# Attention by scan and two expert layers: two vector sums given to GpSimd, and VectorE's dependent neighbours taken apart

### What does this kernel compute?

```python
mag = np.sqrt(a_re * a_re + a_im * a_im)
scale = np.minimum(mag, 0.999) / (mag + 1e-06)
a_re_n, a_im_n = (a_re * scale, a_im * scale)
for t in range(S):
    ar, ai = (a_re_n[:, :, t, :, None], a_im_n[:, :, t, :, None])
    new_re = ar * S_re - ai * S_im
    new_im = ar * S_im + ai * S_re
    kv = np.einsum('bhd,bhe->bhde', k[:, :, t], v[:, :, t])
    S_re, S_im = (new_re + kv, new_im)
    y[:, :, t] = np.einsum('bhd,bhde->bhe', q[:, :, t], S_re)
```

### What was edited?

- GpSimd gets the half sums of the phase (`half_sums`) for units 1 to 15 and the sum of squares (`sums`) for units 2 to 15. The half sums wait for the phase's product, the sum of squares also for the update of level 2. Unit 0 and unit 1's sum of squares stay on VectorE. GpSimd's list gets one configuration instruction ahead of its first sum, which stood ahead of the dense part before.
- ScalarE squares the decays of unit t + 2 in stage t, not those of t + 3, and `squares(2)` ahead of the loop goes. It copies and widens the decay before it takes the angle.
- On VectorE, `half_angle` is split in `scaled_half` and `times_im`, with `decay` before and `double(t, 1)` between them; `magnitude` in `less_squared`, `over_root` and `whole_magnitude`, with `double(t, 5)` and `update(t, 5)` between. The first odd queries come behind the first even scores. Level 1's update comes ahead of its masked copy, and the phase before that copy too.
- TensorE makes the scores of level 1's update (`scores(t, 2)`) before the increments, not behind them.

```diff
--- before.py
+++ after.py
@@ -177,7 +177,7 @@
 
         names = """const_in bias_set v_zeroed r_zeroed a_in0 a_in1 kq_in0 kq_in1 v_in0 v_in1 x_out0 x_out1
             squared rooted z_done h_done angle n_done cs_done turn_out r_twice r_wide y_out act_step
-            summed den_done r_done half_done phase_in phi_done rotated updated evacuated states dve_step
+            summed phase_set den_done r_done half_done phase_in phi_done rotated updated evacuated states dve_step
             scored last_out turned inc_done y_filled tri_set zeros_set zeros_out
             w_high w_low xin_in0 xin_in1 tr_filled xh_done xl_done
             scored_head updated_head
@@ -467,7 +467,6 @@
                 rows_out("q", QT[0], 0, f)
             sides(1)
             reciprocals(1)
-            squares(2)
             for t in STAGES[2:]:
                 for g in both:
                     if live(t - 1):
@@ -477,12 +476,13 @@
                         (share_of_sum, share_of_magnitude)[g](t + 1)
                 if live(t + 1):
                     act.preload_act_table_set("trig_and_small")
-                    angle(t + 1)
                     repeat_decay(t + 1)
                 if live(t - 1):
                     if t == 1:
                         act.wait_ge(s["r_zeroed"], 1)
                     decay_wide(t - 1)
+                if live(t + 1):
+                    angle(t + 1)
                 if t == LAST:
                     weights_high(0, 14)
                 if t == LAST + 1:
@@ -494,8 +494,8 @@
                         act.wait_ge(s["updated"], update_no(t - 1, 2))
                     for f in range(4):
                         rows_out("r", RT[(t + 1) % 2], t + 1, f)
-                if live(t + 3):
-                    squares(t + 3)
+                if live(t + 2):
+                    squares(t + 2)
                 if live(t + 2):
                     sides(t + 2)
                 if live(t + 1):
@@ -538,6 +538,24 @@
             pool.tensor_copy(tri_b[:, 0, :], upto)
             pool.tensor_copy(tri_b[:, 1, :], tri[:, 1, :]).then_inc(s["tri_set"], 1)
 
+            def half_sums(u):
+                S = by_chunk(sg)
+                pool.wait_ge(s["phase_set"], u)
+                pool.wait_ge(s["turned"], fill_no["phase", u - 1, 1] + 1)
+                pool.tensor_tensor(pt, S[:, :, 0:4:2], S[:, :, 1:4:2], ALU.add).then_inc(s["phase_in"], 1)
+
+            def sums(u):
+                pool.wait_ge(s["squared"], u + 1)
+                pool.wait_ge(s["den_done"], u)
+                pool.tensor_tensor(m2, sx, sy, ALU.add).then_inc(s["summed"], 1)
+
+            for t in STAGES[2:]:
+                if live(t + 1):
+                    half_sums(t + 1)
+                if live(t + 2):
+                    pool.wait_ge(s["updated"], update_no(t, 4))
+                    sums(t + 2)
+
         @block.vector
         def _(dve):
             tt, stt = dve.tensor_tensor, dve.scalar_tensor_tensor
@@ -574,6 +592,20 @@
                     dve.wait_ge(s["abs_set"], 1)
                 tt(of_head(den, h), m, of_head(ax[u % 2], h), ALU.add).then_inc(first_of("den_done", h), 1)
 
+            def less_squared(u):
+                dve.wait_ge(s["rooted"], u + 1)
+                parts_done.append(step(tt(c0, m2, s2, ALU.subtract)))
+
+            def over_root():
+                settle(parts_done[-1])
+                parts_done.append(step(tt(c0, c0, w0, ALU.mult)))
+
+            def whole_magnitude(u):
+                settle(parts_done[-1])
+                step(stt(out=mag, in0=c0, scalar=0.5, in1=s0, op0=ALU.mult, op1=ALU.add))
+                settle()
+                tt(den, mag, ax[u % 2], ALU.add).then_inc(s["den_done"], 1)
+
             def residue(u, h=None):
                 dve.wait_ge(first_of("z_done", h), u + 1)
                 residue_done.append(step(tt(of_head(z1, h), of_head(den, h), of_head(z0, h), ALU.mult)))
@@ -585,6 +617,14 @@
                 settle()
                 tt(of_head(tn, h), z, of_head(raw["im"][u % 2][:, :], h), ALU.mult).then_inc(first_of("half_done", h), 1)
 
+            def scaled_half(u):
+                settle(residue_done[-1])
+                half_scaled.append(step(stt(out=z1, in0=z1, scalar=-2.0, in1=z0, op0=ALU.add, op1=ALU.mult)))
+
+            def times_im(u):
+                settle(half_scaled[-1])
+                tt(tn, z1, raw["im"][u % 2][:, :], ALU.mult).then_inc(s["half_done"], 1)
+
             def decay(u):
                 dve.wait_ge(s["h_done"], u + 1)
                 stt(out=rr[:, :, 0, :], in0=by_token(mag), scalar=0.999, in1=by_token(hh), op0=ALU.min, op1=ALU.mult).then_inc(s["r_done"], 1)
@@ -593,7 +633,10 @@
                 if u == 0 and h == 0:
                     dve.wait_ge(s["side_set"], 2)
                 dve.wait_ge(first_of("angle", h), u + 1)
-                turned_done.append(step(tt(of_head(sg, h), of_head(side, h), of_head(al, h), ALU.mult)))
+                if u:
+                    tt(sg, side, al, ALU.mult).then_inc(s["phase_set"], 1)
+                else:
+                    turned_done.append(step(tt(of_head(sg, h), of_head(side, h), of_head(al, h), ALU.mult)))
 
             def half_sums(u, h=None):
                 heads = slice(0, 2) if h is None else slice(h, h + 1)
@@ -635,7 +678,7 @@
                 dve.wait_ge(s["scored"], score_no(u, 0) + 1)
                 tt(pairs(K, 1, 0), pairs(K, 1, 0), pairs(R, 1, 1), ALU.mult).then_inc(s["updated"], 1)
 
-            e_done, residue_done, turned_done = {}, [], []
+            e_done, residue_done, turned_done, half_scaled, parts_done = {}, [], [], [], []
 
             def double(u, l):
                 a = flat(RT[u % 2]) if l == 0 else flat(E[l])
@@ -757,8 +800,8 @@
                     first_keys(t)
                     double(t, 0)
                     first_queries(t, 0)
+                    first_scores(t, 0)
                     first_queries(t, 1)
-                    first_scores(t, 0)
                     first_scores(t, 1)
                 if t == LAST:
 
@@ -786,17 +829,18 @@
                     continue
                 if A2:
                     residue(t + 1)
-                    half_angle(t + 1)
                     decay(t + 1)
-                if t == 0:
-                    sums(2)
+                    scaled_half(t + 1)
                 if L:
                     double(t, 1)
-                    level_scores(t, 1)
+                if A2:
+                    times_im(t + 1)
+                if L:
                     update(t, 1)
                 if A2:
                     phase(t + 1)
-                    half_sums(t + 1)
+                if L:
+                    level_scores(t, 1)
                 if Y:
                     states(t - 1, 0)
                 if L:
@@ -818,12 +862,15 @@
                     double(t, 4)
                     update(t, 4)
                 if A1:
-                    magnitude(t + 2)
+                    less_squared(t + 2)
                 if L:
                     double(t, 5)
+                if A1:
+                    over_root()
+                if L:
                     update(t, 5)
-                if live(t + 3):
-                    sums(t + 3)
+                if A1:
+                    whole_magnitude(t + 2)
 
         @block.tensor
         def _(pe):
@@ -984,11 +1031,11 @@
                     spare_early(t, 2 if t < LAST else 1)
                 if t == LAST:
                     last_scores(2)
+                elif L:
+                    pe.wait_ge(s["updated"], update_no(t, 2))
+                    scores(t, 2)
                 if Y:
                     increments(t - 1)
-                if L and t < LAST:
-                    pe.wait_ge(s["updated"], update_no(t, 2))
-                    scores(t, 2)
                 if t == 0:
                     spare_early(t, 12)
                 if t == LAST:
```

### What did one profiled run look like?

One profiled execution on the slowest core, in us unless ns is written; L12 is line 12 of the kernel. 1 busy time (PEld: TensorE's weight loads), 2 busy tenths in 40 slices (PEclk: granted clock), 3 DMA queues, 4 the chain that ended last, 5 costly groups with the idle time before them and its releaser, 6 DMA issues.

```text
span 1303.2 us, 28918 instructions
## 1 busy us (share of the span) xinstructions
PE 1239.5 (95%) x12184; PEld 1082.7 (83%) x12184; DVE 709.6 (54%) x1037; ACT 661.0 (51%) x1236; POOL 177.4 (14%) x163
## 2 busy tenths in 40 slices
PE   6899999999999999999999999999999999999997
PEld 5788888888888888888888888888887899999996
DVE  6999999999999987512112111121123533344442
ACT  8888888888888856122221212212222444444443
POOL 1000000000000000111231412314134111111111
PEclk9999999999999998999999999999999999999999
DMA  7125666655565435300020100000003333344443
GB/s 139 38 56 154 168 185 185 186 157 153 165 167 156 130 104 201 133 25 1 7 44 1 42 8 7 19 1 25 1 7 91 90 113 121 139 140 137 137 143 118
DMA packets 198690, 126.85 MB, mean 97 GB/s; under 512 B 159388, under 2 KB 178627, under 8 KB 198576
## 3 DMA queue, kind: packets, MB, share of 16 engines
q1 hardware_dynamic: 192656, 115.43, 30.3%
q0 software_dynamic: 4352, 9.47, 2.0%
q10 hardware_dynamic: 1568, 0.30, 0.1%
HBM read 73.04 MB, written 53.70 MB: 97 GB/s over the span
## 4 chain that ended last, share of the span: by engine, by line
PE 59%; DMA 0%; issue 0%; POOL 0%; ACT 0%; DVE 0%; POOLq 0%; ACTq 0%
PE m_a L1558 12%; PE m_x L1572 12%; PE m_b L1558 11%; PE e_y L1705 10%; PE e_h L1696 10%; PE m_tr L1593 1%; PE e_tr L1666 1%; PE m_tr L1586 1%; PE m_tr L1579 1%; PE m_x L1671 0%; PE m_a L1603 0%; DMA xs_scratch<-x2s,pos 0%; DMA xe<-xs_scratch 0%; POOL xs_scratch L1351 0%; PE e_tr L1680 0%
## 5 line engine op out<-in xcount | busy, mean ns | idle before, releaser
L1464 DVE TENSOR_TENSOR pr<-asb,m_b 128x512 f32<-128x512 f32 x72 | 49.6, 688 | 333.4 <-ACT asb L1274 333.4
L1274 ACT COPY asb<-m_a 128x512 f32<-128x512 f32 x72 | 42.3, 588 | 345.1 <-PE m_b L1558 345.1
L901 PE MATMUL score<-QK 96*64 96x32 f32 x5376 | 183.7, 225 | 12.3 <-DVE QK L636 4.8
L901 PEld LDWEIGHTS score<-QK 96*64 96x64 f32 x5376 | 171.6, 139 | 27.2 <-DVE QK L636 8.0
L1363 POOL TENSOR_TENSOR pl<-pr,ph 128x512 fp32r<-128x512 f32 x71 | 91.4, 1288 | 332.5 <-ACT ph L1280 332.5
L666 DVE TENSOR_TENSOR QK<-QK,E 96x1536 f32<-96x1536 f32 x75 | 131.6, 1755 | 2.4 <-PE score L901 2.4
L1527 DVE SCALAR_TENSOR_TENSOR hl<-e_h,hh 128x512 fp32r<-128x512 f32 x64 | 44.3, 692 | 147.7 <-ACT hh L1317 147.7
L1696 PE MATMUL e_h<-xeh,early 128*128 128x512 f32 x384 | 119.8, 390 | 0.2 <-DVE xel L1518 0.2
L861 PE MATMUL turn<-msk,arena 128*96 128x128 f32 x576 | 85.4, 283 | 25.0 <-ACT QK L389 12.6
L861 PEld LDWEIGHTS turn<-msk,arena 128*96 128x96 f32 x576 | 56.2, 126 | 43.4 <-ACT QK L389 19.3
L1572 PE MATMUL m_x<-ph,WH 128*128 128x512 f32 x216 | 88.3, 409 | 0.6 <-POOL pl L1363 0.6
(11 more groups left out here) (245 smaller groups left out, 2844.4 us busy)
## 6 DMA issues: line engine op xcount, KB each, us to landing
xs_scratch<-zeros SPq DMA_DIRECT2D x12, 3072.0 KB, 11.3
raw<-w SPq DMA_DIRECT2D x19, 1536.0 KB, 6.9
xe<-xs_scratch SPq DMA_DIRECT2D x8, 768.0 KB
arena<-a_re SPq DMA_DIRECT2D x32, 144.0 KB, 2.7
arena<-k SPq DMA_DIRECT2D x32, 144.0 KB, 2.8
arena<-q SPq DMA_DIRECT2D x32, 144.0 KB, 3.0
vB<-v SPq DMA_DIRECT2D x64, 72.0 KB, 2.7
x_scratch<-y_sb SPq DMA_DIRECT2D x32, 144.0 KB, 2.9
```

Source lines behind the costliest of these rows:

```text
L901: last = pe.matmul(score[n % 2][CH * g:CH * g + CH, a * HALF:(a + 1) * HALF], KT[i][0:R2, h, c * CH:(c + 1) * CH], x, start=True, stop=True)
L1274: act.copy(asb[:, n % 2, :], ap_[n % 2][:, 0:TW]).then_inc(s["a_out"], 1)
L1464: dve.tensor_tensor(pr[:, n % 2, :], asb[:, n % 2, :], bp_[n % 2][:, 0:TW], ALU.mult).then_inc(s["prod_done"], 1)
```

### How long did it take before?

| | |
|---|---|
| three runs | 1306.67, 1304.51, 1306.30 us; median 1306.3 |
| profiled execution | 1304.98 us, of which the span of the trace is 1303.2 |
| attention | to 516 us |
| dense layer | 516 to about 1000 us |
| experts | the rest |
| busy over the span | PE 1239.5 us (95%), DVE 709.6 (54%), ACT 661.0 (51%), POOL 177.4 (14%) |

### What happened to the run time?

New time over old: 0.9933, so faster.

| | before | changed |
|---|---|---|
| median of 10 runs | 1306.4 us (1304.5 to 1308.1) | 1297.5 us (1293.5 to 1302.4) |
| ratio | | 0.9933 [0.9918, 0.9948] |
| profiled execution | 1304.98 us | 1296.41 us, span 1294.6 |
| VectorE, GpSimd busy | 709.6 us, 177.4 us | 690.3 us (1008 instructions), 206.0 us |
| stage 7, F to F | 29.90 us | 29.02 us |

Faster, as forecast, by 8.9 us, 0.7%, where about 12 were worked out. F and R are, as in the prediction, the first update of the keys (now L679) and the phase's reduction (now L650).

A forecast was written before the change was run, and what follows sets the result against it. VectorE's list bounds F to R, a ScalarE and TensorE chain R to F; stages 1 to 12 give -9.5, stages 0, 13, 14 -0.9, -0.68, -0.73: together -11.8 from 1305.8, 1294.0 us, range 1291 to 1297.

The forecast's parts named there:

- F to R on VectorE alone: VectorE's own list from first keys' update to phase reduction: shrinks from 16.83 to 16.10 us a stage.
- the half angle's separation: VectorE, F to R, residue chain split up: one of two dependence penalties of 0.11 us goes.
- The phase without a dependent follower: VectorE, F to R: L596 loses its dependent follower, spacing 0.78 to 0.67 us, saving 0.11 us.
- the separation of residue and decay: VectorE, F to R, residue chain split up: two 0.11 us penalties go, together 0.23 us with rounding.
- separating dependent neighbours buys nothing: Rival: VectorE flushes between any two instructions, so 0.45 us a stage stays; 1300 us; chance 0.06.
- R to F, 12.96: Phase reduction to first keys: ScalarE and TensorE's chain sets a floor of 12.96 us, against 13.07 before.
- GpSimd's reads: GpSimd's SBUF reads hold VectorE's small doubling behind the second scan: 0.05 us charged, bounds 0 and 0.25.
- The chain behind VectorE: F to R through TensorE and ScalarE: R possible at F + 15.87, VectorE ready at 16.15, slack 0.28 us.
- the rival: The chain takes over: phases or rows come 0.65 us later, 0.4 us a stage lost; 1299.6 us; chance 0.10.
- Stage 0: First stage, without scans: waits on phases and wide update shrink, 0.8 us plus 0.1 between R and F; -0.9.
- waits for the half angle 0.8 us longer: SP's queue, before loading decays now wanted a stage later: priced at nothing.
- The last stage, "0": Stage 15 and the second part's start wait on weights loaded from stage 14's rotation and move with it: 0.

The follow-up runs named there:

- f2_sum_behind_reduction: c2_fill_ahead with only the sum of squares back on VectorE, behind the reduction and the next level's wide update, ahead of the rotation: 1293.6 us.
- e1_half_angle_whole: c2_fill_ahead with the half angle's last product again right behind the scaling step it reads: 1293.0 us.
- d1_residue_whole: c2_fill_ahead with residue, scaled half and half angle in a row and the decay last: 1302.4 us.
- d2_magnitude_whole: c2_fill_ahead with the magnitude's four steps in a row ahead of level 5's doubling and update: 1292.0 us.
- d3_sums_beside_rotation: c2_fill_ahead with GpSimd's sum of squares waiting for the update of level 3, not level 2, so it stands beside the rotation: 1448.2 us.
- c2_fill_ahead: Changed kernel, with the final register load asserted, and SyncE's zero fill issued ahead of the decays' load instead of behind it: 1291.5 us.
- the control: Changed kernel with only one register load at the end of SyncE's list asserted instead of assumed, no work moved: 1295.9 us.
- c4_sums_on_vector: Changed kernel, with the final register load asserted, and both sums back on VectorE, sum of squares ahead of the phase reduction, new order kept: 1306.9 us.

### Why was the prediction right, and where it was off?

**F to R on VectorE alone, 16.10, with GpSimd's hold 16.15.** Measured 16.08 to 16.10, and 16.04 without the hold (f2_sum_behind_reduction). Its terms: half sums 0.28, measured 0.32 in the new place; the half angle's separation 0.11, measured 0.12 (e1_half_angle_whole). The phase without a dependent follower, the separation of residue and decay, and the first odd queries behind the first scores had no kernel of their own (d1_residue_whole was meant to have the second); they are shown only by spacings of 0.67, 0.67 and 0.87 us in VectorE's timeline and by the sum. The rival "separating dependent neighbours buys nothing" is refuted by e1_half_angle_whole.

**R to F, 12.96.** Measured 12.94, with idle time before F as forecast, though in three places (0.29, 0.31 and 0.29 us) and not in one of 0.6 to 0.9. That the sum of squares is worth only 0.11 us there, and not its 0.66, is what f2_sum_behind_reduction shows (0.16 before the doubling's 0.06 is taken off), and that splitting the magnitude is worth nothing is what d2_magnitude_whole shows.

**GpSimd's reads.** The charge was 0.05 us on the small doubling; measured 0.06. The sum of squares was put at 1.45 us (1.41), the half sums at 0.55 (0.59). That a scan and a masked copy beside GpSimd are spared was an extrapolation from one 0.18 us instruction. It held for these two, each under way 0.16 us when GpSimd started, and for the tail issued behind; a scan that starts while GpSimd works did not occur, since the half sums were done before the first one. How narrow this is, d3_sums_beside_rotation shows: one update later, and the kernel is 10% slower than without any change.

**The chain behind VectorE**, with 0.28 us of slack: VectorE did bound, no idle time before R. ScalarE's conversion in the stage shown above:

```profile
221.73 0.65 ACT L375 ACTIVATE arena<-turn 128x576 int32<-128x576 f32 x1 [1.13 <-PE turn L931]
```

It ended at F + 15.69, 0.41 us before R, and not at F + 15.87. The prediction's own terms (9.77 + 1.52 + 3.88 + 0.65) give 15.82; the slip changes nothing. d1_residue_whole shows that the rival was near: 1.6 us of waiting for the decay turned it over.

**Stage 0.** -0.9 us worked out, -1.08 measured (30.40 to 29.32). The 2.06 us before R stayed to the hundredth; the stretch F to R shrank from 17.31 to 16.37 because everything ahead of it came earlier.

**What failed** is the line that SyncE "waits for the half angle 0.8 us longer before loading decays that are now wanted a stage later", priced with others "at nothing". The load of the decays indeed hurt nobody. But behind that wait on SyncE's queue stands, in twelve stages, the zero fill, and nothing was said of it. Measured from R, the fills of stages 8, 9 and 10 went out 6.98, 6.65 and 7.07 us ahead before, and 5.89, 6.23 and 6.26 after: R had moved forward, the wait back. The fills' ends, and TensorE's dry spells with them, slid 1.1, 0.4 and 0.8 us deeper into the scores behind R, and the spells grew from none, 0.69 and 0.47 us to 1.21, 1.11 and 1.46. They fall into R to F, where in either kernel only about 0.45 us of such a spell stays without effect: 0.69 cost 0.23 there before, 1.21 cost 0.75 after. One of them was followed by a fall of the granted clock. Cost: 3.6 - 0.6 = 3.0 us in the profile, 4.5 us by c2_fill_ahead against the control. The distance from R does not decide alone: in stages 2 to 6, 11 and 12 the fill went out 6.24 to 6.26 us ahead of R too, and TensorE did not run dry.

That the forecast came within 3.5 us is in part luck, since its errors pull against each other. Without the stalls the sum of the F to F stretches would have shrunk by 13.2 us, 1.4 more than the 11.8 worked out, since stages take 29.03 and not 29.11 us and stage 0 gave more. The stalls took 3.0 of it, and 1.9 went where nothing had been forecast to change, in the last stage and behind it.

**The last stage, "0".** It took 35.93 us to the dense part against 34.78 in the profiled runs, but 34.10 in the control's: it differs from trace to trace. The clock does not explain it, since it stood at the lower level for 3.4 us of it in the changed kernel and the control, and for 6.8 in the kernel before. Why is open. That the stalls, with a fall of the clock in some runs, make the changed kernel's runs spread over 9 us is inferred: c2_fill_ahead, without stalls, spreads over 1.4, and the mean granted clock of the changed kernel's runs goes with their time (0.994 in the fastest, 1293.5 us; 0.983 in the slowest, 1302.4). The +0.78 us behind 507 us was not followed.

### What carries over to other kernels?

Cut the stage at its few meeting points and ask of each stretch which engine's list, or which chain, bounds it: the same 0.67 us instruction cost 0.63 us in one stretch and 0.12 in the other. When an edit makes one queue wait longer, read what is queued behind the wait to the end, bulk work that has done no harm so far too (a fill whose end slid a microsecond took a third of the gain). Before handing work to GpSimd, list what VectorE does during it: beside a masked copy and a scan that read PSUM it cost 0.06 us, one update later, beside products of SBUF inputs, 10% of the kernel's time.

### What did the runs show of the hardware that was not expected?

- TensorE ran dry for 0.35 to 1.5 us with nothing to wait for, 14 times in the five traces in which the fill is not issued ahead. Each time it went on 11.8 to 12.0 us (once 11.5) behind the issue of a 3 MB fill of 11.6 us, which filled the DMA engines (88% busy from 280 to 285 us), and 1.2 to 1.4 us behind the end of a 16 KB packet of queue 8, named "instruction". That packet was the queue's first since the fill's issue, and had started 9.3 to 9.7 us behind it. The spells went when the fill was issued elsewhere. That instructions are fetched behind the fill's packets would fit all of it, and would say why most fills did no harm; whose instructions the packets bring is not shown.
- GpSimd, started 0.15 us into the first of two products that VectorE issues back to back, waited for both (3.72 us); VectorE's doubling of 0.20 us then took 1.40 us behind GpSimd.
- A dependent neighbour on VectorE costs 0.78 us where an independent one of the same size costs 0.67, at 128x576.
- A stall of 1.46 us on TensorE was followed by 3.4 us at half clock, one of 0.86 us in c4_sums_on_vector too, and one of 1.47 us in the control by none. In d3_sums_beside_rotation, with 3 us of waiting in every stage, more than half of the time in the stages ran at half clock.
